# A spectral filter and a rational feed-forward layer on one core: the second layer's large product from fp32 words to 16-bit halves

### Which function is being tuned?

```python
X = np.fft.rfft(x, axis=1)                    # x: 4 x 3008 x 256
Yr = Xr @ w_r - Xi @ w_i + b_r
Yi = Xr @ w_i + Xi @ w_r + b_i
Y = soft_threshold(Yr, 0.01) + 1j * soft_threshold(Yi, 0.01)
y = np.fft.irfft(Y, n=3008, axis=1).reshape(12032, 256)

h = y @ w_in                                  # 256 -> 2048
P = a[0] + a[1] * h + a[2] * h**2 + a[3] * h**3
Q = 1.0 + abs(b[0]) * abs(h) + abs(b[1]) * h**2
out = (P / (Q + 1e-06)) @ w_out               # 2048 -> 256
```

### Which lines change?

g_hi is written in bf16, and the second layer's weights are split into two fp16 halves after a scaling by a power of two. The scale is taken from the largest value of w_out, as was already done for w_in, and is given back in a_out, where the output leaves PSUM. The product with g_lo keeps fp32r words: a third copy of the weights, wout_word, is made by GpSimd ahead of the first slot. Loads and maxima of the weights move by some preparation steps.

```diff
-W_AT = 16
+W_AT, WO_AT = 14, 22
+W_IN_AT, W_OUT_AT = (8, 10, 12, 13), (15, 17, 19, 21)
...
-        wout_hi, wout_lo = sb("wout_hi", P, FB, D, dt=F32R), sb("wout_lo", P, FB, D, dt=F32R)
+        wout_hi, wout_lo = sb("wout_hi", P, FB, D, dt=F16), sb("wout_lo", P, FB, D, dt=F16)
+        wout_word = sb("wout_word", P, FB, D, dt=F32R)
...
-        g_hi, g_lo = several("g_hi", 3, P, GB, TOK, dt=F32R), several("g_lo", 2, P, GB, TOK, dt=F32R)
+        g_hi, g_lo = several("g_hi", 3, P, GB, TOK, dt=BF16), several("g_lo", 2, P, GB, TOK, dt=F32R)
...
-                if u % 2 == 0 and 6 <= u < 22:
-                    load_weight(u // 2 - 3)
+                if u % 2 == 0 and 4 <= u < 20:
+                    load_weight(u // 2 - 2)
...
-                        mm = pe.matmul(o_ps[:, h, 0:w], wout_hi[:, f, h * P:(h + 1) * P], g_lo[q % 2][:, j, 0:w],
+                        mm = pe.matmul(o_ps[:, h, 0:w], wout_word[:, f, h * P:(h + 1) * P], g_lo[q % 2][:, j, 0:w],
...
-                    act.activation(weight(win_hi, wout_hi, i), stage(i), ACT.Copy, scale=-1.0).then_inc(w_hi, 1)
+                    act.wait_ge(k_wo, 6)
+                    act.activation(weight(win_hi, wout_hi, i), stage(i), ACT.Identity, scale=wo_scale[:, 0:1]).then_inc(w_hi, 1)
...
-                if W_AT + 2 <= u < W_AT + 10:
+                if W_AT + 2 <= u < W_AT + 6:
                     weight_hi(u - W_AT - 2)
+                if WO_AT + 2 <= u < WO_AT + 6:
+                    weight_hi(u - WO_AT + 2)
...
             act.wait_ge(w_lo, 8)
+            act.wait_ge(w_word, 4)
...
-            dve.tensor_scalar(a_out[:, :], a_sb[:, 0:1], -1.0, None, ALU.mult).then_inc(k_a, 1)
...
+            def scale_of_wo(bank):
+                dve.wait_ge(w_sum, 2)
+                dve.wait_ge(e4, WO_AT - 1)
+                dve.tensor_reduce(wo_all[:, :], bank[:, D:D + 4], mybir.AxisListType.X, ALU.max).then_inc(k_wo, 1)
...
+                dve.reciprocal(wo_rec[:, :], wo_binade[:, :]).then_inc(k_wo, 1)
+                dve.tensor_scalar(wo_k[:, :], wo_binade[:, :], 2.0 ** -3, None, ALU.mult).then_inc(k_wo, 1)
...
+                dve.tensor_scalar(wo_scale[:, :], wo_rec[:, :], 2.0 ** 3, None, ALU.mult).then_inc(k_wo, 1)
...
+                dve.tensor_scalar(a_out[:, :], a_sb[:, 0:1], wo_k[:, 0:1], None, ALU.mult).then_inc(k_a, 1)
...
-                if u in (10, 12, 14, 15):
-                    largest((10, 12, 14, 15).index(u))
+                if u in W_IN_AT + W_OUT_AT:
+                    largest((W_IN_AT + W_OUT_AT).index(u))
...
-                                         in1=g_hi[r % 3][:, :, 0:cols(r)].bitcast(F32),
+                                         in1=g_hi[r % 3][:, :, 0:cols(r)],
...
+            for i in range(4, 8):
+                pool.wait_ge(s_w[i], 16)
+                pool.wait_ge(k_wo, 6)
+                pool.tensor_scalar(weight(win_hi, wout_word, i), stage(i), wo_scale[:, 0:1], None, ALU.mult).then_inc(w_word, 1)
```

More of the change, by code:

```diff
@@ L229, in spectral_ffn @@
         w_top, w_all, w_binade, w_rec, w_k = (sb(n, P, w) for n, w in
-                                              (("w_top", 4), ("w_all", 1), ("w_binade", 1), ("w_rec", 1), ("w_k", 1)))
+                                              (("w_top", 8), ("w_all", 1), ("w_binade", 1), ("w_rec", 1), ("w_k", 1)))
         w_scale = sb("w_scale", P, 1)
+        wo_all, wo_binade, wo_rec, wo_k, wo_scale = (sb(n, P, 1) for n in ("wo_all", "wo_binade", "wo_rec", "wo_k", "wo_scale"))
         y_top, y_binade = sb("y_top", P, B), sb("y_binade", P, B)
@@ L277, in spectral_ffn @@
         k_act, k_dve, k_a = sem("k_act"), sem("k_dve"), sem("k_a")
-        w_hi, w_lo = sem("w_hi"), sem("w_lo")
+        w_hi, w_lo, w_word, k_wo = sem("w_hi"), sem("w_lo"), sem("w_word"), sem("k_wo")
         s_ident, k_one, k_c5, e5r = sem("s_ident"), sem("k_one"), sem("k_c5"), sem("e5r")
@@ L523, in sum_x, with sum_w @@
                           start=True, stop=True).then_inc(x_tot, 1)
-            def sum_w(bank):
-                pe.wait_ge(w_max, 4)
+            def sum_w(first, bank):
+                pe.wait_ge(w_max, first + 4)
                 pe.wait_ge(k_w, 2)
-                pe.matmul(bank[:, D:D + 4], over_n[:, :], w_top[:, :], start=True, stop=True).then_inc(w_sum, 1)
+                pe.matmul(bank[:, D:D + 4], over_n[:, :], w_top[:, first:first + 4], start=True, stop=True).then_inc(w_sum, 1)
             def sum_y(n, bank):
@@ L637, in _ @@
                         pe.wait_ge(k_w, 3)
+                    if u == WO_AT + 2:
+                        pe.wait_ge(k_wo, 1)
                     if u == X_AT[1] + 2:
@@ L642, in _ @@
                     step_s4(u - 2, (d0, d1)[u % 2][:, :])
-                if u == W_AT:
-                    sum_w((d0, d1)[u % 2])
+                if u in (W_AT, WO_AT):
+                    sum_w(0 if u == W_AT else 4, (d0, d1)[u % 2])
                 if u == X_AT[1]:
@@ L773, in evacuate_s4 @@
                     act.wait_ge(w_sum, 1)
+                if c == WO_AT - 2:
+                    act.wait_ge(w_sum, 2)
                 if c in X_BEHIND:
@@ L879, in _ @@
                     if t == 0:
-                        act.wait_ge(k_a, 5)
+                        act.wait_ge(k_a, 6)
                     if t < NT - 1:
@@ L1018, in scale_of_w @@
                 dve.tensor_scalar(w_k[:, :], w_binade[:, :], 2.0 ** -3, None, ALU.mult).then_inc(k_w, 1)
-                dve.wait_ge(k_a, 6)
+                dve.wait_ge(k_a, 5)
                 dve.wait_ge(k_w, 7)
@@ L1027, in scale_of_w @@
                 dve.wait_ge(k_cw, 4)
+            def scale_of_wo(bank):
+                dve.wait_ge(w_sum, 2)
+                dve.wait_ge(e4, WO_AT - 1)
+                dve.tensor_reduce(wo_all[:, :], bank[:, D:D + 4], mybir.AxisListType.X, ALU.max).then_inc(k_wo, 1)
+                dve.wait_ge(k_wo, 1)
+                dve.tensor_scalar(wo_all[:, :], wo_all[:, :], 2.0 ** -90, None, ALU.max).then_inc(k_wo, 1)
+                dve.wait_ge(k_wo, 2)
+                dve.tensor_scalar(wo_binade[:, :].bitcast(I32), wo_all[:, :].bitcast(I32), 0x7F800000, None,
+                                  ALU.bitwise_and).then_inc(k_wo, 1)
+                dve.wait_ge(k_wo, 3)
+                dve.reciprocal(wo_rec[:, :], wo_binade[:, :]).then_inc(k_wo, 1)
+                dve.tensor_scalar(wo_k[:, :], wo_binade[:, :], 2.0 ** -3, None, ALU.mult).then_inc(k_wo, 1)
+                dve.wait_ge(k_wo, 4)
+                dve.tensor_scalar(wo_scale[:, :], wo_rec[:, :], 2.0 ** 3, None, ALU.mult).then_inc(k_wo, 1)
+                dve.wait_ge(k_wo, 5)
+                dve.tensor_scalar(a_out[:, :], a_sb[:, 0:1], wo_k[:, 0:1], None, ALU.mult).then_inc(k_a, 1)
+                dve.wait_ge(k_wo, 6)
             def measure(n, bank):
@@ L1060, in weight_lo @@
                 else:
-                    dve.scalar_tensor_tensor(out=weight(win_lo, wout_lo, i), in0=stage(i), scalar=-1.0,
-                                             in1=weight(win_hi, wout_hi, i).bitcast(F32),
+                    dve.scalar_tensor_tensor(out=weight(win_lo, wout_lo, i), in0=stage(i), scalar=wo_scale[:, 0:1],
+                                             in1=weight(win_hi, wout_hi, i),
                                              op0=ALU.mult, op1=ALU.subtract).then_inc(w_lo, 1)
@@ L1084, in _ @@
                     dve.tensor_scalar(minus_one[:, :], ident[:, :], -1.0, None, ALU.mult).then_inc(k_one, 1)
-                if u in (10, 12, 14, 15):
-                    largest((10, 12, 14, 15).index(u))
+                if u in W_IN_AT + W_OUT_AT:
+                    largest((W_IN_AT + W_OUT_AT).index(u))
                 if u == W_AT + 1:
                     scale_of_w((d0, d1)[W_AT % 2])
-                if W_AT + 3 <= u < W_AT + 11:
+                if u == WO_AT + 1:
+                    scale_of_wo((d0, d1)[WO_AT % 2])
+                if W_AT + 3 <= u < W_AT + 7:
                     weight_lo(u - W_AT - 3)
+                if WO_AT + 3 <= u < WO_AT + 7:
+                    weight_lo(u - WO_AT + 1)
                 soft(u - 1, h_ps[1][:, (u - 1) % 2, :])
```

### What did one profiled run look like?

The page is one execution under the profiler, slowest core; times in us unless marked ns, Lnnn a source line. Parts: engine busy times, 40 slices in busy tenths (PEclk is TensorE's granted clock), DMA queues, the critical chain, the costliest instruction groups (busy, mean ns, idle before and its releaser), DMA issues.

```text
span 1406.0 us, 21581 instructions
## 1 busy us (share of the span) xinstructions
PE 1366.8 (97%) x7406; PEld 963.7 (69%) x7406; DVE 1308.3 (93%) x1630; ACT 1209.7 (86%) x1750; POOL 632.6 (45%) x417
## 2 busy tenths in 40 slices
PE   7988999999999999999999999999999999999997
PEld 3865677677777776777777776776766666666666
DVE  5676999999999989999999999999999999999998
ACT  4687998988988989888888988888888889898985
POOL 0001544444444444444445545545545555555554
PEclk9999999999999999999999999999999999999999
DMA  8986666666457656656555656555555545555453
GB/s 275 283 245 141 150 159 140 139 145 152 105 125 160 151 111 142 131 119 132 118 125 116 129 111 131 124 115 110 117 113 111 117 90 118 116 111 115 86 100 72
DMA packets 97850, 188.07 MB, mean 134 GB/s; under 512 B 11152, under 2 KB 57680, under 8 KB 97744
## 3 DMA queue, kind: packets, MB, share of 16 engines
q0 software_dynamic: 29952, 98.58, 38.3%
q1 hardware_dynamic: 67792, 88.12, 21.3%
HBM read 50.60 MB, written 37.49 MB: 63 GB/s over the span
## 4 chain that ended last, share of the span: by engine, by line
PE 75%; DVE 12%; DMA 4%; issue 3%; POOL 2%; ACT 2%; SPq 0%; ACTq 0%; POOLq 0%
PE h_ps L569 28%; PE o_ps L599 10%; PE o_ps L584 10%; PE o_ps L586 10%; PE d L484 6%; DVE den L1118 3%; PE d L546 3%; DVE num L1124 3%; DVE g_hi L1113 3%; PE d L502 2%; POOL g_lo L1203 2%; DVE num L1138 2%; DMA spec<-s_out 2%; PE d L477 2%; PE d L471 2%
## 5 line engine op out<-in xcount | busy, mean ns | idle before, releaser
L1203 POOL TENSOR_TENSOR g_lo<-num,sq 128x940 fp32r<-128x940 f32 (+1 forms) x205 | 474.3, 2314 | 65.5 <-DVE num L1124 64.1
L1195 POOL DMA_DIRECT2D den<-sq x208 | 182.5, 877 | 695.6 <-ACT sq L820 467.2
L584 PE MATMUL o_ps<-g_hi,wout_hi 128*128 128x470 f32 (+1 forms) x832 | 341.3, 411 | 2.1 <-DVE g_hi L1113 2.1
L586 PE MATMUL o_ps<-g_hi,wout_lo 128*128 128x470 f32 (+1 forms) x832 | 309.7, 373 | 0.0
L569 PE MATMUL h_ps<-yt_hi,win_hi 128*128 128x470 f16 (+1 forms) x832 | 300.7, 361 | 4.0 <-DVE num L1141 4.0
L569 PE MATMUL h_ps<-yt_lo,win_hi 128*128 128x470 f16 (+1 forms) x832 | 298.7, 359 | 0.0
L569 PE MATMUL h_ps<-yt_hi,win_lo 128*128 128x470 f16 (+1 forms) x832 | 298.7, 359 | 0.0
L1138 DVE TENSOR_TENSOR num<-h_ps,num 128x940 f32<-128x940 f32 (+1 forms) x208 | 232.4, 1117 | 32.8 <-ACT num L823 31.2
L1141 DVE SCALAR_TENSOR_TENSOR num<-num,coef,h_ps 128x940 f32<-128x940 f32 (+1 forms) x208 | 245.2, 1179 | 7.4
L1118 DVE SCALAR_TENSOR_TENSOR den<-den,g_hi 128x940 f32<-128x940 f32 (+1 forms) x208 | 250.6, 1205 | 0.2
L1113 DVE SCALAR_TENSOR_TENSOR g_hi<-num,sq 128x940 fp32r<-128x940 f32 (+1 forms) x208 | 231.7, 1114 | 0.1
(11 more groups left out here) (153 smaller groups left out, 1528.9 us busy)
## 6 DMA issues: line engine op xcount, KB each, us to landing
den<-sq POOLq DMA_DIRECT2D x200, 470.0 KB, 4.4
z_in<-spec SPq DMA_DIRECT2D x96, 128.0 KB, 3.1
spec<-s_out SPq DMA_DIRECT2D x96, 128.0 KB, 2.9
xw<-in_x SPq DMA_DIRECT2D x31, 384.0 KB, 5.1
out_t<-o_sb SPq DMA_DIRECT2D x25, 470.0 KB, 5.1
spec<-s1w SPq DMA_DIRECT2D x56, 192.0 KB, 3.3
zp_in<-spec SPq DMA_DIRECT2D x22, 480.0 KB, 5.1
inv_in<-in_inv SPq DMA_DIRECT2D x96, 64.0 KB, 2.3
```

Source lines behind the costliest of these rows:

```text
L584: pe.matmul(o_ps[:, h, 0:w], wout_hi[:, f, h * P:(h + 1) * P], g_hi[q % 3][:, j, 0:w], start=f == 0, stop=False)
L586: mm = pe.matmul(o_ps[:, h, 0:w], wout_lo[:, f, h * P:(h + 1) * P], g_hi[q % 3][:, j, 0:w], start=False, stop=False)
L1203: pool.tensor_tensor(g_lo[r % 2][:, :, 0:cols(r)], ring(num, r), ring(sq, r), ALU.mult).then_inc(n_g, 1)
```

### What were the times without the change?

| | |
|---|---|
| time, median of 3 runs | 1408.68 us (1407.75 to 1409.11) |
| the profiled execution | 1407.91 us, its span 1406.0 us |
| PE busy | 1366.8 us (97%) |
| PE weight loads busy | 963.7 us (69%) |
| DVE busy | 1308.3 us (93%) |
| ACT busy | 1209.7 us (86%) |
| POOL busy | 632.6 us (45%) |
| mean granted TensorE clock | 0.997 |

### What happened to the run time?

Change in run time: -1.0%.

The changed kernel takes 1393.62 us (median of 4 runs, 1392.8 to 1395.07) against 1408.66 us for the kernel before (4 runs): a ratio of 0.9895, with a 95% interval of 0.9882 to 0.9907. The profiled execution's span fell from 1406.0 to 1391.0 us.

A forecast was written before the change was run, and what follows sets the result against it. TensorE and VectorE were taken as close together, TensorE fuller from 300 to 600 us, VectorE from 1200 us on. 1408.7 - 11 (matmul saving) + 1.5 (preparation) gave about 1399 us, range 1387 to 1408 us.

The forecast's parts named there:

- The mechanism: Eight matmuls a slot that take the rounded quotient: step falls from 0.213 us to the fp16 pace of 0.199 us.
- The size on TensorE: Eight matmuls a slot, 0.014 us less each: 0.11 to 0.12 us a slot, about 24 us over 208 slots.
- VectorE unchanged: Large VectorE operations of a slot, each one pass over 940 fp32 elements (1.21 us reading g_hi): no change expected.
- The preparation: Before the first slot: four more VectorE maxima, a chain of small operations, four GpSimd products; 1 to 2 us added.
- about 16 fall behind, where TensorE's lead shrinks and turns, and I count 4, a quarter: After 600 us: of about 16 us saved on TensorE, 4 count; before it, 7 of about 8.
- The way to the other side: VectorE takes back nearly all, GpSimd's four products (about 9 us) hold the first group: about 1413 us; slower, chance 0.09.

### Why was the prediction right, and which term was off?

**The mechanism was right and shown.** The prediction said that the eight matmuls with the rounded quotient would step at the fp16 pace and that this is the gain. They went from 215 to 199 ns. With 16 bits on TensorE alone and words on VectorE the kernel took 1394.75 us; with bf16 on VectorE alone and words on TensorE 1410.35 us; with words on both and the new preparation kept 1410.01 us; the changed kernel takes 1393.62 us and the one before 1408.66 us. The main cause of the 15 us is therefore the shorter step of these matmuls on TensorE, which set the pace of the first 144 of the 208 slots (from 130 to 1050 us over nine tenths of the chain of waits are matmuls; the chain follows the work that ended last back through what each step waited for).

**The size on TensorE was nearly right.** Forecast were 0.11 to 0.12 us a slot and 24 us in all; 8 x 0.016 us is 0.13 us a slot, 27 us in all. The forecast had read the words' step as 213 ns from one slot.

**VectorE unchanged was right.** Its pass that writes g_hi took 1114 ns before and 1113 ns after.

**The preparation was right in size.** Forecast were 1 to 2 us; the first slot opened 1.8 us later in the profiled execution, and with the words put back the kernel was 1.05 us slower than the one before, with an interval that reaches zero. The 1.8 us come from one trace each; in four more traces with the same preparation the first slot opened 2.0 to 4.5 us later than in the one of the kernel before. GpSimd's four products took 11.3 us, not the forecast 9:

```profile
102.44 11.31 POOL L1232 TENSOR_SCALAR wout_word<-sq,wo_scale 128x1024 fp32r<-128x1024 f32 x4 [102.01 <-DVE wo_scale L1052]
```

They ended at 113.8 us, before VectorE's last split of the weights did (116.6 us), so they held nothing.

**The term that was mis-sized: "about 16 fall behind, where TensorE's lead shrinks and turns, and I count 4, a quarter".** Slot 72 opened at 602.8 us before and 596.1 us after: with the later first slot, 8.5 us were won up to there, where 7 were counted, and 8.3 us behind it, not 4. The step that failed is to have turned the busy shares of two engines (VectorE 93.8% of 300 to 600 us; 97.4% against TensorE's 92.9% from 1200 us on) into a share of the saving that passes. Here most of the saving passed as long as VectorE had idle time left, and almost nothing after that:

| stretch | VectorE idle before, us | TensorE's saving | won by the change | won with half of the products left out as well |
|---|---|---|---|---|
| slots 0 to 79 | 33.3 | 10.3 | 9.2 | 29.3 |
| slots 80 to 143 | 9.9 | 8.3 | 6.6 | 9.8 |
| slots 144 to 206 | 2.3 | 8.1 | 1.0 | 1.2 |

The last column is the changed kernel without four of its eight 16-bit products a slot, against the kernel before. It took a further 64, 51 and 50 us off TensorE in the three stretches and came near VectorE's idle time and no further. So the change won 16.8 us in the slots and lost 1.8 ahead of them: 15.0 us of span, where 11 - 1.5 had been forecast. Behind slot 144 less than the counted quarter came (1.0 of 8.1 us), in slots 72 to 143 far more (7.3 of 9.3 us).

The profile of before had the answer. The chain of waits from 600 to 1050 us runs over 90% on matmuls, while VectorE was busy 97%, and VectorE's idle time in each stretch gives the bound. The chain alone isn't enough: from 1050 to 1370 us it still gave matmuls 38%, yet an eighth of the saving came. The Trainium skill, page "Perfetto Trace Analysis", section "Identifying the Most-Contended Engine", warns that the busy share of matmuls doesn't measure the distance to the limit. The traces agree: TensorE's busy share is 97% before and after, while the shorter steps gave 15 us. The following section of the page, "Optimization Strategy", says that the most contended engine can change over a kernel; here it does near slot 144.

**The way to the other side did not come.** It had VectorE taking nearly everything back and GpSimd's products holding the first group. The first is true only of the last 64 slots, a quarter of the time; the second is ruled out by the 113.8 us above.

### What carries over to other kernels?

When two engines are nearly equally busy, cut the kernel into its stretches and ask the chain of waits of each one; then take for each stretch, as the upper bound of the gain, the smaller of the saving and the neighbour's idle time. An operand's format pays on the engine that it makes faster: here fp32 words against 16 bits are worth 16 ns of 215 on a 470-column matmul of TensorE, and nothing on VectorE, whose passes took 1113 ns either way. After this change more savings on TensorE are nearly spent: leaving out 0.80 us a slot gave only 22 us, and 0.2 us behind slot 144.

### What did the runs show of the hardware that was not expected?

**The step of the word matmuls is shorter than the record of their weight load.** The load records halve with the change (189 to 99 ns), which looks like the whole cause. In the last tile, with 282 columns, the word matmuls of the kernel before step every 0.13 us although each load's record still lasts 0.19 us (timelines of the matmuls and of the weight loads):

```profile
1385.79 0.29 PE L586 MATMUL o_ps<-g_hi,wout_lo 128*128 128x282 f32 x1
1385.92 0.29 PE L584 MATMUL o_ps<-g_hi,wout_hi 128*128 128x282 f32 x1
1386.05 0.29 PE L586 MATMUL o_ps<-g_hi,wout_lo 128*128 128x282 f32 x1
```

```profile
1385.79 0.19 PEld L584 LDWEIGHTS o_ps<-g_hi,wout_hi 128*128 128x128 f32 x1
1385.92 0.19 PEld L586 LDWEIGHTS o_ps<-g_hi,wout_lo 128*128 128x128 f32 x1
1386.05 0.19 PEld L584 LDWEIGHTS o_ps<-g_hi,wout_hi 128*128 128x128 f32 x1
```

At 470 columns a load of that length therefore had room within 215 ns. The steps are 131 ns for words and 120 ns for 16 bits at 282 columns, 215 and 199 at 470: (215 - 131) / 188 = 0.45 ns a column for words, (199 - 120) / 188 = 0.42 for 16 bits. So 11 of the extra 16 ns are there at 282 columns already. Where they arise no run shows: the weight loads may still have a part in them, and every run changed the formats of both operands together. The Trainium skill, page "TensorE: Matmul & The Clock Gate", section "Back-to-back issue gap", gives columns / 2.4 + 2.5 ns for an isolated matmul at the full clock (granted were 1.00 from 300 to 1200 us); estimated by it, 470 columns take 198 ns and 282 take 120 ns. The 16-bit matmuls here agree (199 and 120 ns), the word matmuls don't (215 and 131 ns). The same section says that streams of weight load and matmul go faster than this formula at 512 columns (131 ns). Here, with a load for every matmul, none of the 2201 steps of the first layer at 470 columns was under 198 ns; for this stream the measurement decides.

**VectorE lost 15 us waiting inside its own instructions.** The multiplication den by g_hi usually takes 1.13 us, but 51 of its 200 full-width instances were over 0.1 us longer (54 before), most near 1.4 us and the longest 2.1 us (2.2 before); together they were 14.8 us over the median (17.1 before). At one of them, in the changed kernel, the timelines of VectorE and GpSimd show:

```profile
175.30 1.40 DVE L1150 SCALAR_TENSOR_TENSOR den<-den,g_hi 128x940 f32<-128x940 f32 x1
176.62 1.12 DVE L1145 SCALAR_TENSOR_TENSOR g_hi<-num,sq 128x940 bf16<-128x940 f32 x1
```

```profile
173.21 2.48 POOL L1239 TENSOR_TENSOR g_lo<-num,sq 128x940 fp32r<-128x940 f32 x1
```

GpSimd's product ends at 175.69 us; the multiplication, issued 0.39 us before that, ends 1.01 us after it. Over all 200 instances of a trace the two groups part cleanly: before the change all 54 long ones overlapped such a product by 0.25 to 1.24 us and none of the others by more than 0.13 us; after it the 50 above 1.25 us overlapped by 0.25 to 1.13 us and the others by 0.24 us at most. Each of these 104 long ones ended 0.99 to 1.01 us after GpSimd's product did. VectorE's two products that read h from PSUM (1.13 and 1.19 us) overlapped a GpSimd product by over 0.2 us in 196 or 197 of their 200 instances and did not grow, so being busy at the same time isn't enough. The Trainium skill, page "SBUF — State Buffer", section "SBUF: two separate sides", says that a VectorE operation with two SBUF inputs and a GpSimd operation that reads SBUF lock each other out for a whole instruction; these rows agree. Another row doesn't: ahead of the first slot, while GpSimd's four products for wout_word ran without a break from 102.44 to 113.75 us, VectorE's pass over two SBUF inputs kept the length that it had outside them (1.28 us at 115.37 us):

```profile
109.29 1.28 DVE L1089 SCALAR_TENSOR_TENSOR wout_lo<-sq,wo_scale,wout_hi 128x1024 f16<-128x1024 f32 x1
```

GpSimd's product there has one SBUF tensor as input, the one in a slot two; whether that is the reason no run shows. The waits are some 2 us shorter in sum after the change, which is the fall from 1205 to 1196 ns in the mean of this multiplication. Moving GpSimd's product to take away the rest was not tried.
